# Range reduction of h·cos(h) in turns: one subtraction on VectorE, absolute value on ScalarE

### What is the reference?

```
# attention in chunks of 64 over q, k, v of 8 x 8 x 576 x 64, giving x of 4608 x 512
h = x @ w_in            # 512 -> 2048
g = h * np.cos(h)
x2 = g @ w_out          # 2048 -> 512
a = x2 @ w1             # 512 -> 1024
b = x2 @ w2
out = (a * b @ w3) @ w_out2
```

### What does the change do?

The high part of `w_in` is a copy scaled by 1/2π and its low part is taken from w_in/2π, so that TensorE makes h in turns. The count of turns is then a plain conversion to an integer, and one subtraction leaves a fraction of a turn. ScalarE takes its absolute value and the sine of π/2 − 2π·|r|; g comes out in turns too, and x2 is multiplied by 2π where it is copied out of PSUM.

```diff
                 act.wait_ge(raw_landed[n // 2 % (RING // 2)], 16 * (n // RING + 1))
-                split_hi(W[:, DESTINATION[weight](2 * i + n % 2), 0, :], raw[:, n % RING, :], w_hi)
+                out, tile = W[:, DESTINATION[weight](2 * i + n % 2), 0, :], raw[:, n % RING, :]
+                if weight == "w_in":
+                    nc.scalar.activation(out, tile, ACT.Copy, scale=1.0 / TWO_PI).then_inc(w_hi, 1)
+                else:
+                    split_hi(out, tile, w_hi)
...
             def count_turns(t, f):
                 act.wait_ge(h_mm, F1 * t + f + 1)
-                positive(act, reduced2, F1 * t + f)
-                nc.scalar.activation(turns[:], hid[:, f % 2, :], ACT.Copy, bias=0.25, scale=0.5 / math.pi
-                                     ).then_inc(turns_done, 1)
+                positive(act, reduced, F1 * t + f)
+                nc.scalar.activation(turns[:], hid[:, f % 2, :], ACT.Copy).then_inc(turns_done, 1)
             def cosine(t, f):
-                act.wait_ge(reduced3, F1 * t + f + 1)
-                nc.scalar.activation(r, r, ACT.Sin, bias=half_pi[:, 0:1]).then_inc(cos_done, 1)
+                n = F1 * t + f + 1
+                act.wait_ge(reduced, n)
+                nc.scalar.activation(r, r, ACT.Abs).then_inc(part_abs, 1)
+
+                act.wait_ge(part_abs, n)
+                nc.scalar.activation(r, r, ACT.Sin, bias=half_pi[:, 0:1], scale=-TWO_PI).then_inc(cos_done, 1)
...
-                    nc.scalar.copy(dst[:, d, :], acc[:, d, :]).then_inc(x2_sb, 1)
+                    nc.scalar.activation(dst[:, d, :], acc[:, d, :], ACT.Copy, scale=TWO_PI).then_inc(x2_sb, 1)
...
-                split_lo(W[:, c, 1, :], raw[:, n % RING, :], W32[:, c, 0, :], w_lo)
+                if weight == "w_in":
+                    nc.vector.scalar_tensor_tensor(W[:, c, 1, :], raw[:, n % RING, :], 1.0 / TWO_PI, W32[:, c, 0, :],
+                                                   ALU.mult, ALU.subtract).then_inc(w_lo, 1)
+                else:
+                    split_lo(W[:, c, 1, :], raw[:, n % RING, :], W32[:, c, 0, :], w_lo)
...
                 dve.wait_ge(turns_done, n)
                 positive(dve, g_done, n - 1)
-                nc.vector.scalar_tensor_tensor(r, turns[:], -TWO_PI_HI, h, ALU.mult, ALU.add).then_inc(reduced1, 1)
-                dve.wait_ge(reduced1, n)
-                nc.vector.scalar_tensor_tensor(r, turns[:], -TWO_PI_LO, r, ALU.mult, ALU.add).then_inc(reduced2, 1)
-
-                dve.wait_ge(reduced2, n)
-                nc.vector.tensor_scalar(r, r, R_MIN, R_MAX, ALU.max, ALU.min).then_inc(reduced3, 1)
+                nc.vector.scalar_tensor_tensor(r, turns[:], -1.0, h, ALU.mult, ALU.add).then_inc(reduced, 1)
```

More of the change, by code:

```diff
@@ L47 @@
 SCALE = 1.0 / math.sqrt(DH)
-TWO_PI_HI = 6.28125
-TWO_PI_LO = 2.0 * math.pi - TWO_PI_HI
-R_MIN, R_MAX = -4.712388, 1.5707962
+TWO_PI = 2.0 * math.pi
 STREAM = ([("w3", 0)] + [("w_out2", i) for i in range(F2 // 2)]
@@ L235, in build @@
         turns_done = sem("turns_done")
-        reduced1 = sem("reduced1")
-        reduced2 = sem("reduced2")
-        reduced3 = sem("reduced3")
+        reduced = sem("reduced")
+        part_abs = sem("part_abs")
         cos_done = sem("cos_done")
```

### Where does the old version spend its time?

One profiled execution on the slowest core, in us unless ns is written; L12 is line 12 of the kernel. 1 busy time (PEld: TensorE's weight loads), 2 busy tenths in 40 slices (PEclk: granted clock), 3 DMA queues, 4 the chain that ended last, 5 costly groups with the idle time before them and its releaser, 6 DMA issues.

```text
span 1449.7 us, 22248 instructions
## 1 busy us (share of the span) xinstructions
PE 1428.9 (99%) x8400; PEld 1166.8 (80%) x8400; DVE 1056.0 (73%) x1728; ACT 678.8 (47%) x1130; POOL 0.7 (0%) x7
## 2 busy tenths in 40 slices
PE   7999999999999999999999999999999999999998
PEld 5778888788887888878878888878888888888887
DVE  5677766686886777867778765447887878767775
ACT  5666655665665656556656543230202011144442
POOL 0000000000000000000000000000000000000000
PEclk9999999999999999999999999999999999999999
DMA  8521111312342223233322165552342435877773
GB/s 312 197 88 59 52 45 52 117 66 88 139 141 87 103 102 125 100 112 114 115 86 112 66 233 190 180 196 102 132 172 104 170 115 180 318 263 257 254 243 132
DMA packets 91238, 207.10 MB, mean 143 GB/s; under 512 B 8944, under 2 KB 10992, under 8 KB 90352
## 3 DMA queue, kind: packets, MB, share of 16 engines
q1 hardware_dynamic: 86640, 195.07, 38.5%
q10 hardware_dynamic: 4480, 10.49, 2.1%
HBM read 121.63 MB, written 83.89 MB: 142 GB/s over the span
## 4 chain that ended last, share of the span: by engine, by line
PE 86%; DVE 7%; ACT 4%; issue 2%; DMA 1%; SPq 0%; ACTq 0%; DVEq 0%
PE banks L664 28%; PE banks L666 27%; PE banks L665 27%; DVE x_parts L1271 1%; DVE g_buf L1371 1%; DVE r_buf L1356 1%; DVE r_buf L1354 1%; ACT x_raw L987 1%; PE banks L734 1%; PE banks L702 1%; PE banks L712 1%; ACT r_buf L1015 1%; ACT hidden_parts L951 1%; DVE r_buf L1359 1%; ACT turns L1009 1%
## 5 line engine op out<-in xcount | busy, mean ns | idle before, releaser
L664 PE MATMUL banks<-x_parts,weights 128*128 128x512 f32 x868 | 346.0, 399 | 3.1 <-issue 1.5
L666 PE MATMUL banks<-x_parts,weights 128*128 128x512 f32 x868 | 338.7, 390 | 0.0
L665 PE MATMUL banks<-x_parts,weights 128*128 128x512 f32 x868 | 338.2, 390 | 0.0
L664 PE MATMUL banks<-hidden_parts,weights 128*128 128x512 f32 x692 | 270.1, 390 | 0.0
L666 PE MATMUL banks<-hidden_parts,weights 128*128 128x512 f32 x692 | 269.4, 389 | 0.0
L665 PE MATMUL banks<-hidden_parts,weights 128*128 128x512 f32 x692 | 269.3, 389 | 0.0
L664 PEld LDWEIGHTS banks<-x_parts,weights 128*128 128x128 f32 x868 | 162.9, 188 | 42.2 <-DVE x_parts L1271 4.1
L666 PEld LDWEIGHTS banks<-x_parts,weights 128*128 128x128 f32 x868 | 162.9, 188 | 35.0
L665 PEld LDWEIGHTS banks<-x_parts,weights 128*128 128x128 f32 x868 | 163.1, 188 | 31.7
L1015 ACT ACTIVATE r_buf<-r_buf,half_pi 128x512 f32<-128x512 f32 x144 | 104.3, 724 | 163.8 <-DVE r_buf L1359 163.3
L1271 DVE TENSOR_TENSOR hidden_parts<-g_buf,hidden_parts 128x512 fp32r<-128x512 f32 x144 | 99.7, 693 | 77.0 <-ACT hidden_parts L951 76.7
(11 more groups left out here) (132 smaller groups left out, 1735.8 us busy)
## 6 DMA issues: line engine op xcount, KB each, us to landing
ready_weights<-ready_unit SPq DMA_DIRECT2D x48, 512.0 KB, 2.6
kq_buf<-kq SPq DMA_DIRECT2D x34, 512.0 KB, 4.5
weights<-ready_weights SPq DMA_DIRECT2D x32, 512.0 KB, 3.2
x_raw<-u_ops SPq DMA_DIRECT2D x56, 256.0 KB, 3.3
raw<-u_ops SPq DMA_DIRECT2D x56, 256.0 KB, 3.7
x_raw<-x_ops SPq DMA_DIRECT2D x19, 512.0 KB, 3.8
v_buf<-vT SPq DMA_DIRECT2D x34, 256.0 KB, 3.1
weights<-ready_weights ACTq DMA_DIRECT2D x16, 512.0 KB, 6.2
```

Source lines behind the costliest of these rows:

```text
L664: nc.tensor.matmul(out, w_h, x_h, start=first, stop=False)
L665: nc.tensor.matmul(out, w_h, x_l, start=False, stop=False)
L666: return nc.tensor.matmul(out, w_l, x_h, start=False, stop=last)
```

### How long did it take before?

| | |
|---|---|
| median of three runs | 1449.74 us |
| the profiled execution | 1451.59 us, span 1449.7 us |
| TensorE busy | 1428.9 us, 99%, granted clock 0.998 |
| VectorE busy | 1056.0 us, 73% |
| ScalarE busy | 678.8 us, 47% |
| first subtraction (L1354) | 144 times, 683 ns each |
| second subtraction (L1356) | 144 times, 692 ns each |
| sine (L1015) | 144 times, 724 ns each |
| integer turns (L1009) | 144 times, 597 ns each |

### What happened to the run time?

Run time stayed within half a per cent, up by 0.2%.

The changed kernel takes 1453.07 us in the median of 15 runs (1451.34 to 1457.86); the kernel before, run beside it, takes 1450.31 us in the median of 15. The ratio is 1.002, with a 95% interval of 1.0013 to 1.0027. It is slower by some 2.8 us where 1.7 us less was forecast.

The account below looks back on a forecast made before the run. The prediction took TensorE to bound the kernel where the change acts. From 1449.7 us it took 2.0 for six block edges and added 0.3 for three loop-opening tiles, giving 1448.0 us, range 1446.0 to 1450.2.

Parts of the forecast that it names:

- the tile that opens a pass of the loop: First tile of each two-block loop pass: ScalarE sets the pace through table loads; about 0.1 us worse, three times.
- VectorE holds TensorE only at the edges: First two-layer stage, chain of waits: VectorE holds TensorE only at block edges, 1.1 us shown over six.
- The block edges: Six edges between blocks: lower parts of x start sooner, covering a stall of about 0.33 us each; about 2 us gained.
- The six waits of 1.1 us: TensorE's waits for low parts of x in the earlier profile, taken as one at each of six block edges.
- the first three low parts of x: At a block edge, on VectorE: forecast to start 1.1 us sooner, then held by ScalarE's casts.
- the last, for which TensorE waited: Last lower part of x at a block edge: forecast some 0.6 us earlier, with the product before it.
- Everywhere else the saving falls into slack: Outside block edges and loop-opening tiles: VectorE's saving of about 1.15 us per tile changes no time.
- The prediction's way to a slower end: Absolute value needs its own table: 2.56 us more a tile, about 1630 us; slower by over 0.2% had 0.10.
- ScalarE's longer pass: Rival in the experiments: absolute value lengthens ScalarE's pass in tiles loading tables for the exponential; no chance given.

### Why was the prediction wrong?

The forecast was 1448.0 us, range 1446.0 to 1450.2; the kernel took 1453.07 us, and the kernel before 1450.31 us beside it. The measured ratio of 1.002 (1.0013 to 1.0027) lies on the border between "within 0.2%", which had a chance of 0.66, and "slower by over 0.2%", which had 0.10.

**The main cause.** VectorE has a loop of two blocks a pass, and in the changed kernel it starts again late after each of its two jumps back: it sat idle 5.00 and 5.21 us, released by no wait that the profile shows, and its first subtraction began 1.77 and 2.41 us after its data were ready. With the loop of this engine alone written out, so that it does not jump, the changed kernel took 1450.38 us, the same as the kernel before (ratio 0.9996, 0.9987 to 1.0005). With two dummy instructions of 0.15 us per tile put where the two large ones had been, it took 1450.43 us with the loop in place. Matmul by matmul in the traces, the two jumps and the tiles behind them cost TensorE 3.24 us, more than the whole lengthening of the span by 2.42 us.

**The step that failed** was the tile that opens a pass of the loop. The prediction said that ScalarE sets the pace there and that the tile comes out about 0.1 us worse, three times. Measured were 1.55 and 1.69 us at two jumps; the first pass of the loop is entered without a jump back and had no such step. With VectorE's loop written out the passages from one block to the next over those places were 1.59 and 1.86 us shorter than in the changed kernel. The sum has no term for VectorE's own restart: it went by the durations of instructions that process data. The trace before showed the restart as a near thing. VectorE had stood for 2.63 us behind the first jump, the turns ended only 0.12 us before it went on, and in the chain that ended last the place is "issue" (start, us, what):

```profile
449.84 2.99 issue
452.83 0.07 DVEq L1435
...
453.02 0.70 DVE r_buf L1354
```

One tile on, TensorE already waited for g, which the prediction passed over when it said that VectorE holds TensorE only at the edges:

```profile
464.31 0.50 PE L664 MATMUL banks<-x_parts,weights 128*128 128x512 f32 x1 [0.21 <-DVE g_buf L1371]
```

In the changed kernel the chain reaches the end of the turns, and "issue" comes behind it:

```profile
452.39 0.61 ACT turns L1011
453.00 1.76 issue
454.76 0.70 DVE r_buf L1363
```

**The block edges were right, and sized low.** Forecast were 0.33 us at each of six edges, 2.0 us in all. Measured were 0.39 to 0.49 us at each, 2.73 us in all. (The six waits of 1.1 us that the prediction took for the six edges are five edges and a later wait; the sixth edge waited 0.11 us.) With respect to ScalarE's casts the first three low parts of x start 1.19 us sooner (1.1 forecast), and the last, for which TensorE waited, 0.76 us sooner (0.6 forecast).

**"Everywhere else the saving falls into slack" was wrong.** In the second tile of blocks 1 to 7 ScalarE loads two tables, one for the exponential and one for the sine, and is the last to finish; there the absolute value adds to ScalarE's chain. The five blocks without a jump before them lost 0.25 to 0.28 us each in that tile, 1.33 us, and the opening of block 0 lost 0.40 us. In block 5 it is 2.70 us from the start of the exponential to VectorE's product before the change, and 3.22 us after it (ScalarE and VectorE before, then after):

```profile
556.03 0.64 ACT L964 ACTIVATE exponentials<-exponentials 128x512 f32<-128x512 f32 x1
...
558.73 0.69 DVE L1371 TENSOR_TENSOR g_buf<-r_buf,banks 128x512 f32<-128x512 f32 x1 [0.18 <-ACT r_buf L1015]
```

```profile
555.74 1.28 ACT L966 ACT_TABLE_LOAD   x1
557.03 0.63 ACT L966 ACTIVATE exponentials<-exponentials 128x512 f32<-128x512 f32 x1
557.57 0.61 ACT L1017 ACTIVATE r_buf<-r_buf 128x512 f32<-128x512 f32 x1
558.20 1.28 ACT L1020 ACT_TABLE_LOAD   x1
559.49 0.72 ACT L1020 ACTIVATE r_buf<-r_buf,half_pi 128x512 f32<-128x512 f32 x1
...
560.25 0.69 DVE L1375 TENSOR_TENSOR g_buf<-r_buf,banks 128x512 f32<-128x512 f32 x1 [0.70 <-ACT r_buf L1020]
```

Without the two jumps the main steps add to 0.40 + 1.33 - 2.73 = -1.0 us, a gain of less than 0.1%. The runs without it (1449.5 to 1450.4 us, ratios 0.999 to 0.9999) are too close to the kernel before to show it as a clear gain.

**The two rivals.** The prediction's way to a slower end, a table of its own for the absolute value, did not come: both traces have 66 table loads, and the pass takes 0.63 us, as estimated. That ScalarE's longer pass were the main loss is ruled out by the two runs named above, which have the same passes.

**Why the restart was late, and what stays open.** The Trainium skill, "Runtime: NRT & Kernel Launch", section on instruction fetch, says that a taken branch to code outside the pages held must wait for a fetch of it. The traces agree: the loop's first instruction came about 3 us behind the branch in every kernel with the loop, and the DMA records show instruction transfers of 8,192 bytes at each jump. In the changed kernel there are five at a jump, against four in each kernel in time where ScalarE and VectorE both jump. With ScalarE's loop written out instead (1451.94 us, VectorE still idle 4.67 and 4.87 us) only VectorE jumps, and the order can be read: one transfer, then the loop's first two instructions, then another transfer, and 1.32 to 1.38 us behind its end the subtraction, the loop's third. So VectorE waited twice for code, where the kernels in time waited once; a contest with ScalarE's jump takes at most a third of a microsecond. That the loop's start had come to lie just ahead of the end of one such transfer fits these times, and it fits that the dummy instructions cured it both ahead of the loop only (1449.67 us) and inside it only (1449.53 us): both moved the start, the second by 4 instructions. It is read from the traces and not tested: the records do not name the engine of a transfer, and no run moved the start alone.

### What carries over to other kernels?

An edit to a hardware loop, or ahead of it, also changes where the code of that engine lies, and the restart behind the jump back got longer by some two microseconds for it here: compare the first instructions after each jump in both traces, look whether they were released by data or by "issue", and count the instruction transfers around the jump. A loss of a few microseconds in such a kernel should be tried with the loop written out, or with dummy instructions in place of what was removed, before the arithmetic of the change is blamed. A pass moved to an engine with slack on average is not free in the tiles where that engine ends last, here those with table loads.

### What did the runs show of the hardware?

- After a jump back VectorE stood idle for 5.00 and 5.21 us in one layout of its code, behind data that were ready 1.77 and 2.41 us earlier; in other layouts of nearly the same code it was there within 2.98 to 3.34 us, held by data.
- The first instruction of VectorE's loop started 2.96 to 3.44 us behind the start of the branch, at all twelve jumps of six kernels. Jumps in time went with two instruction transfers of 8,192 bytes, late ones with three (where ScalarE jumped too, its two are taken off).
- A table load took 1.28 us; in 58 of 66 cases after the change the next activation started 1.29 to 1.30 us after the load's start, in the others later.
- The absolute value of 128 x 512 float32 in place took 0.63 us on ScalarE (0.61 to 0.64), with no table load of its own, under the table of the exponential as well as under that of the sine.
